# GpSimd's two long subtractions per weight granule, taken in pieces of 256 columns

### What is the reference?

```python
# q, k, v: (4, 8, 576, 64); moe: D=512, E=8, F=1024; moe2: d_ff=2048
def _attn_ref(q, k, v):
    scores = (q @ k.T) / sqrt(D) + alibi_bias      # causal, window of 128 keys
    attn = softmax(scores)
    return attn @ v
def _moe_ref(x, w_gate, w1, w2):                   # x: (2304, 512)
    logits = x @ w_gate
    P = np.exp(logits - logits.max())
    for _ in range(8):
        P /= P.sum(1, keepdims=True) + 1e-09
        P /= P.sum(0, keepdims=True) + 1e-09
        P *= N / E
    for e in range(E):
        out += P[:, e:e + 1] * (np.maximum(x @ w1[e], 0.0) @ w2[e])
    return out
def _moe2_ref(x, w_in, w_out):
    h = x @ w_in
    return np.maximum(0.01 * h, h) @ w_out
```

### What was edited?

GpSimd's subtraction into `up_lo` (1,792 columns) becomes seven of 256, one for each operand, and that into `down_lo` (1,024 columns) becomes four of 256. The last piece of each signals. Nothing else is changed; VectorE's sums in PSUM are as before.

```diff
@@ split_up
                 pool.wait_ge(w_step, base + 4)
-                g.tensor_tensor(up_lo[s][:, :], stage_up[:, FG:], up_hi[s][:, :], ALU.subtract).then_inc(up_split, 1)
+                for op in range(OPS):
+                    part = slice(op * FG, (op + 1) * FG)
+                    last = g.tensor_tensor(up_lo[s][:, part], raw(op), up_hi[s][:, part], ALU.subtract)
+                last.then_inc(up_split, 1)
@@ split_down
                 pool.wait_ge(w_step, 5 * n + 5)
-                g.tensor_tensor(down_lo[s][:, :], stage_down[:, :], down_hi[s][:, :], ALU.subtract
-                                ).then_inc(down_split, 1)
+                for c in range(0, 2 * D, FG):
+                    part = slice(c, c + FG)
+                    last = g.tensor_tensor(down_lo[s][:, part], stage_down[:, part], down_hi[s][:, part], ALU.subtract)
+                last.then_inc(down_split, 1)
```

### What did one profiled run look like?

How to read it: one execution, slowest core, us unless ns; L and a number is a source line. 1 busy time by engine, 2 the same in 40 slices (tenths; PEclk the granted TensorE clock), 3 DMA queues, 4 the chain that set the end, 5 groups by cost and what they waited for, 6 DMA issues and landing times.

```text
span 2198.7 us, 35718 instructions
## 1 busy us (share of the span) xinstructions
PE 2084.9 (95%) x12475; PEld 1855.0 (84%) x12475; DVE 1159.6 (53%) x2552; ACT 621.4 (28%) x1712; POOL 1214.7 (55%) x935
## 2 busy tenths in 40 slices
PE   4766998999999999999999999999999999999999
PEld 3544887899999999998899999999999998998998
DVE  3443256665555555555545545545545555666565
ACT  3454121222222222223322222222222233334332
POOL 7788344445545556546645555555555556567551
PEclk7898699999999999999999999999999999999999
DMA  2221010111111111111111111111111101111211
GB/s 99 74 83 62 20 39 31 43 43 43 47 44 40 47 46 39 47 47 39 49 48 39 48 48 38 48 48 38 48 47 39 45 32 58 39 39 49 92 39 44
DMA packets 30868, 104.72 MB, mean 48 GB/s; under 512 B 3920, under 2 KB 3920, under 8 KB 30800
## 3 DMA queue, kind: packets, MB, share of 16 engines
q1 hardware_dynamic: 30800, 103.84, 13.8%
HBM read 99.11 MB, written 4.72 MB: 47 GB/s over the span
## 4 chain that ended last, share of the span: by engine, by line
PE 86%; POOL 8%; DVE 3%; issue 2%; DMA 0%; ACT 0%; SPq 0%; DVEq 0%; POOLq 0%
PE bank L1156 15%; PE bank L1157 15%; PE bank L1158 14%; PE bank L1131 13%; PE bank L1136 13%; PE bank L1134 13%; POOL sc L345 5%; POOL x_lo L447 1%; PE bank L1045 1%; PE bank L1114 1%; POOL up_lo L361 1%; DVE sc L721 1%; DVE row_sum L820 1%; DVE pt_sb L738 1%; PE bank L1172 0%
## 5 line engine op out<-in xcount | busy, mean ns | idle before, releaser
L1131 PE MATMUL bank<-x_hi,up_hi 128*128 128x256 f32 (+1 forms) x2240 | 670.8, 299 | 21.9 <-ACT u L555 13.4
L811 DVE SCALAR_TENSOR_TENSOR acc<-bank,gate,acc 128x512 f32<-128x512 f32 x495 | 371.6, 751 | 575.2 <-PE bank L1158 575.2
L1136 PE MATMUL bank<-x_hi,up_lo 128*128 128x256 f32 (+1 forms) x2240 | 670.9, 300 | 0.0
L1134 PE MATMUL bank<-x_lo,up_hi 128*128 128x256 f32 (+1 forms) x2240 | 670.2, 299 | 0.0
L1156 PE MATMUL bank<-down_hi,hs_hi 128*128 128x512 f32 x1440 | 571.1, 397 | 0.4 <-DVE hs_lo L923 0.4
L1157 PE MATMUL bank<-down_lo,hs_hi 128*128 128x512 f32 x1440 | 570.7, 396 | 0.0
L1158 PE MATMUL bank<-down_hi,hs_lo 128*128 128x512 f32 x1440 | 563.0, 391 | 0.0
L1131 PEld LDWEIGHTS bank<-x_hi,up_hi 128*128 128x128 f32 x2240 | 427.9, 191 | 50.9 <-ACT u L555 14.3
L1134 PEld LDWEIGHTS bank<-x_lo,up_hi 128*128 128x128 f32 x2240 | 428.0, 191 | 23.6
L1136 PEld LDWEIGHTS bank<-x_hi,up_lo 128*128 128x128 f32 x2240 | 428.2, 191 | 0.1
L361 POOL TENSOR_TENSOR up_lo<-stage_up,up_hi 128x1792 fp32r<-128x1792 f32 x80 | 324.7, 4058 | 6.4
(11 more groups left out here) (108 smaller groups left out, 1901.2 us busy)
## 6 DMA issues: line engine op xcount, KB each, us to landing
stage_up<-w_up SPq DMA_DIRECT2D x80, 512.0 KB, 3.2
stage_down<-w_down SPq DMA_DIRECT2D x80, 512.0 KB, 3.2
qk<-qk SPq DMA_DIRECT2D x16, 608.0 KB, 3.7
v_nat<-v SPq DMA_DIRECT2D x16, 320.0 KB, 2.9
result<-acc SPq DMA_DIRECT2D x16, 256.0 KB, 2.6
result<-acc SPq DMA_DIRECT2D x4, 128.0 KB, 2.8
wg<-moe_w_gate SPq DMA_DIRECT2D x1, 16.0 KB, 5.5
```

The lines of the kernel that those rows point to most:

```text
L811: last = d.scalar_tensor_tensor(out=to, in0=y[:, :], scalar=share(g, tile, e), in1=to, op0=ALU.mult, op1=ALU.add)
L1131: m.matmul(to[:, 0:n], up_hi[s][:, w], x_hi[u][:, x], start=first and c == 0, stop=False, skip_group_check=True)
L1134: m.matmul(to[:, 0:n], up_hi[s][:, w], x_lo[u][:, x], start=False, stop=False, skip_group_check=True)
L1136: last = m.matmul(to[:, 0:n], up_lo[s][:, w], x_hi[u][:, x], start=False, stop=c == 1, skip_group_check=True)
```

### How fast was the old version?

| what | value |
|---|---|
| median of 3 runs | 2211.54 us (2203.27 to 2211.78) |
| profiled execution | 2200.45 us, span 2198.7 us |
| PE (TensorE matmul) busy | 2084.9 us, 95% |
| DVE (VectorE) busy | 1159.6 us, 53% |
| POOL (GpSimd) busy | 1214.7 us, 55% |
| ACT (ScalarE) busy | 621.4 us, 28% |
| POOL's part of the chain that ended last | 8% |

### What was predicted before the run?

TensorE was taken to set the time where the change acts, with GpSimd having slack there. 2.6 us at the boundaries and 1.3 us in the attention stage made about 4 us, +0.2%: 2214 us, range 2204 to 2221.

### Did it help?

The changed kernel took 2191.04 us (median of 4 runs, 2189.47 to 2192.83), the kernel before 2211.66 us (median of 4, 2203.27 to 2212.34).

What follows compares the result with a forecast made beforehand.

Steps and rivals of the forecast that it cites:

- VectorE gains nothing: VectorE's sum in PSUM takes 0.42 us during GpSimd's long subtraction and 0.42 to 0.43 us after it, so no gain.
- The loop and the slack: Over 80 granules the pieces cost GpSimd 105 us more, 1.31 us each, out of waits of 6.78 and 4.45 us.
- The boundaries: At three phase starts TensorE waits for x's last low part behind the up subtraction; each 0.88 us longer, 2.6 us.
- The attention stage: GpSimd splits the first granule between two normalisations, on the chain; both subtractions in pieces cost 1.3 us more.
- The strongest way to the other side: Pieces wait for the previous write, 1.2 us each: 6.7 us more a granule, about 20 us, 2232 us; slower: chance 0.08.
- the faster side: Whole kernel faster by over 0.5%: chance 0.05, against 0.87 for within 0.5%.

### Why was the prediction wrong?

**The main cause.** GpSimd's long up subtraction held up VectorE. In four of the eight rounds that normalise the gate (they run beside granules 3 to 6 of the 80, a granule being the weights of 256 hidden columns), VectorE's addition of the epsilon to 18 row sums started 0.3 to 0.4 us after a subtraction of 1,792 columns and lasted 3.7 us, until that subtraction ended; the same addition took 0.18 us in the other four rounds. TensorE stood behind it, through a sum in PSUM and two copies of ScalarE, for 13.4 us in four gaps, three of them with a stretch at 1.2 GHz behind it. With pieces of 256 columns the additions take 0.4 to 0.5 us, the gaps are 1.1 us in all, the granted clock is 1.00, and the stretch of the four rounds falls from 116.6 to 98.3 us. Nothing else was found that makes the kernel faster: pieces in these four granules alone gave ratio 0.9924, and no pieces but a wait of GpSimd until the row work was done gave 0.9918 and 0.9914, as much as the best of three comparisons of the whole change (0.9916, 0.9957 and 0.9931).

**The step that failed: "VectorE gains nothing".** The forecast put VectorE's gain at nothing, and so TensorE's behind it. It took this from sums in PSUM, 0.42 us beside the long subtraction and after it. The rows were right and the conclusion too wide: those operations have at most one input in SBUF. The addition works from SBUF to SBUF and the scaling of the gate reads two SBUF tensors, and these are held up: with the addition left out, the scaling took 3.5 us in its stead and the kernel 2203.3 us (2205.7 before); with the row sums and reciprocals in PSUM neither was held up and it took 2190.6 us (2205.4 before). The clue was in views that the forecast had: the chain of the page before has DVE row_sum L820, this addition of 18 columns, at 1% of the span, and TensorE's longest waits after the attention stage were four on a copy of ScalarE, 13.4 us in all. The forecast asked where GpSimd is on the chain, and not what else on the chain GpSimd lengthens.

**For how long.** VectorE is held up for as long as one instruction of GpSimd lasts, and gets its turn between two. With the up subtraction in two halves the addition took 1.84 us and the scaling 1.84 us after it, and the time stayed (ratio 0.9998). With the subtraction done twice they took 3.75 and 3.83 us, and the kernel took 19 us more. So a piece has to be shorter than what VectorE can afford to wait, twice. The Trainium skill states such a lock on the page "SBUF — State Buffer", in the section "SBUF: two separate sides": the pair of SBUF ports that VectorE and GpSimd share is an exclusive lock, held for a whole instruction by whichever starts first, a GpSimd operation or one of VectorE's in a 2-port mode or, where GpSimd's reads SBUF, with two SBUF inputs. The trace of the kernel before agrees: the subtraction ends at 309.08 + 4.03 = 313.11 us and the addition at 309.39 + 3.74 = 313.13 us. That the scaling waits fits its two SBUF inputs. The addition has one, and no run shows in which mode it works.

**The loop and the slack: right.** The pieces cost GpSimd 103 us over 80 granules (105 forecast), paid out of its waits for TensorE. With the down subtraction alone in pieces nothing changed (ratio 0.9999).

**The boundaries: right.** 2.6 us were forecast at the three places where new token operands begin, and TensorE's waits there grew by 2.5 us, from 7.1 to 9.6. From granule 7 to the end, a stretch that holds all three, the profiled execution after took 3.8 us more than the one before. The other 1.3 us are busy time of TensorE with the same matmuls; whether the pieces cost it is open, since two executions of one kernel without pieces there differed by 1.5 us in the same stretch.

**The attention stage: small, as forecast.** 1.3 us were forecast for the first granule; pieces there alone gave ratio 0.9999 (0.9987 to 1.0011), which holds 1.3 us and rules out 3.

**The strongest way to the other side: missed its side.** It looked for the danger in pieces that wait for each other, at 1.2 us each. None of its rows shows that price, and a piece follows the last after 0.70 us. The real surprise lay on the faster side, to which the forecast gave 0.05.

**The sum as it should have been.** 18.2 us saved in the four rounds (12.3 of them gaps; the other 5.9 are the same matmuls, which took 103.1 us in granules granted 0.94, 1.00, 0.94 and 0.89 of the clock and 97.2 us at 1.00), less 2.5 to 3.8 us at the boundaries and 1.3 us in the attention stage: 13.1 to 14.4 us, ratio 0.9941 to 0.9935. Three comparisons of the whole change gave 0.9916, 0.9957 and 0.9931, in the mean 0.9935. The intervals of the first two do not meet, and why is open; their profiled executions differ only in the time up to granule 3 (307.7, 315.6 and 307.5 us), which varied as much among kernels that do not differ there. The forecast's own sum is also 1.4 us off its last line: about 4 us on the 2211.54 us measured before gives 2215.4, not 2214.

### What carries over to other kernels?

Ask of a long GpSimd instruction with SBUF operands not only what waits for it but which VectorE operations with two SBUF inputs, or such as this addition of a constant from SBUF to SBUF, run beside it: the waiting is counted in their own busy time, so look for short operations with long or uneven durations (0.18 and 3.7 us for the same 18 columns). The cheapest cure is order, a wait that starts the long instruction after the short ones where its engine has slack (0.9914), or the operands moved to PSUM (0.9935). Cutting it in pieces works when the pieces are short enough, costs its engine about 0.15 us a piece, and gives part of the gain back wherever that engine is on the chain.

### What did the runs show of the hardware?

- A reduction from SBUF (0.29 us) and, in the kernel without the addition, a reciprocal from SBUF to SBUF (0.27 us) of VectorE were not held up by GpSimd's subtraction; the addition of a constant on the same 18 columns was, and took 3.7 us. So working from SBUF to SBUF is not by itself what is held up.
- A gap of TensorE can cost more than its length, and not the same each time. Behind four gaps of 3.36 us each the granule's granted clock was 0.94, 1.00, 0.94 and 0.89, and its matmuls took 1.6, 0.0, 1.6 and 2.8 us longer than at 1.00.
- It goes both ways, and outside these rounds too. Where VectorE took low parts of x from two SBUF tensors (the first two of these rows), these took 2.09 and 1.26 us, against 0.83 us for the same subtraction where nothing disturbs it; GpSimd's difference and cast beside them, in the kernel before, took 1.33 and 2.16 us, against 0.74 and 1.69 us elsewhere:

```profile
1045.18 2.09 DVE L888 TENSOR_TENSOR x_lo<-acc,x_hi 128x640 fp32r<-128x640 f32 x1
...
1049.51 1.26 DVE L888 TENSOR_TENSOR x_lo<-acc,x_hi 128x640 fp32r<-128x640 f32 x1
...
1046.54 1.33 POOL L352 TENSOR_TENSOR stage_up<-stage_up 128x256 f32<-128x256 f32 x1
...
1050.15 2.16 POOL L359 CAST up_hi<-stage_up 128x1792 fp32r<-128x1792 f32 x1
```

- The same code took 25.2 us from granule 1's first difference to granule 2's in the profiled execution of the kernel before (254.90 to 280.08 us) and 31.5 us with the row sums in PSUM (258.52 to 290.04 us), where it is no different. TensorE's granted clock from 255 to 285 us was 0.79 in the one and 0.56 in the other, with TensorE busy throughout in both. This alone moves an execution by 6 us; over the 17 profiled executions this piece took 25.1 to 31.5 us, and the same kernel, with the whole change, had 25.2, 26.9 and 25.2 us.
